# Seven slots of 120 rows in a Fourier and feed-forward kernel, with a regrouped first batch

### What does this kernel compute?

```python
def _attn_ref(x):                      # x: (4, 3008, 256) float32
    X = np.fft.fft(x, axis=1)
    X = np.fft.fft(X, axis=2)
    return X.real.astype(np.float32)

def _moe_ref(x, w_in, w_out):          # w_in: (256, 2048), w_out: (2048, 256)
    h = x @ w_in
    g = h * (1.0 / (1.0 + np.exp(-h)))
    return (g @ w_out).astype(np.float32)
```

### What does the change do?

The 32 values of n2 and the extra one (index 32) used to be 4 groups x 8 slots, with the extra one as 24 more rows of the first slots. Now 33 values lie in 5 groups x 7 slots of 120 rows each, padded with zeros to 35. A batch's second part of the 47-point transform has three slots instead of four. In the first batch the slots are worked in groups of 2, 2, 2 and 1: TensorE folds the sums and differences of the first two groups by accumulation, as it did for every slot, and VectorE does it for the last two groups (`corner_x`). The queue loads the first two slots of x before the 47-point table, all of `w_in` before the first scratch store, and both halves of `w_out` before the middle column's store. Six weight transforms (four odd, two even) stand before the first 64-point tile, with the middle column's steps between them; the middle column is now one product of 48 columns and one turning product. ScalarE rounds the quarters of `w_out` behind the gates of units 0, 1 and 2.

```diff
-GROUPS, SLOTS = 4, 8
-ROWS1 = K1 * GROUPS
-ROWS0 = ROWS1 + K1
+GROUPS, SLOTS = 5, 7
+ROWS = K1 * GROUPS
+N2_ROWS = GROUPS * SLOTS
 XBUF = 4
+PARTS = [(0, 4), (4, SLOTS)]
+FIRST_GROUPS = [(0, 2), (2, 4), (4, 6), (6, 7)]
+FOLDED_BY_PE = 2
+WEIGHTS = [(odd, q) for odd in (1, 0) for q in range(4)]
+EARLY_WEIGHTS = 6
...
-DFT47_AFTER = [18, 19, 30, 31]
+DFT47_AFTER = [18, 19, 28, 29]
...
-AM_SLOT, UM_FIRST_SLOT, UV_SLOT, UM_SLOT = SLOTS, SLOTS + 1, SLOTS + 2, SLOTS + 4
-FIRST_SLOT = SLOTS + 5
+GROUP_SLOT = [0, 1, 2, 4]
+AM_SLOT, UT_SLOT, UM_SLOT, UV_SLOT = 3, 5, 6, 7
+FIRST_SLOT = 9
...
             def load_x(b, c):
-                if not isinstance(b, int) or b or c >= XBUF:
+                if c >= XBUF:
                     sp.wait_ge(xs_ready, b * SLOTS + c - XBUF + 1)
-                n = ROWS0 if c == 0 else ROWS1
-                sp.dma_start(xin[0:n, c % XBUF], x[b, c, 0:n]).then_inc(x_loaded[c % XBUF], 16)
+                elif not isinstance(b, int):
+                    sp.wait_ge(xs_ready, b * SLOTS)
+                sp.dma_start(xin[:, c % XBUF].rearrange("p (h s) o d -> p h (s o d)", h=2),
+                             x[b, c].rearrange("h p n -> p h n")).then_inc(x_loaded[c % XBUF], 16)
...
             load_x(0, 0)
+            load_x(0, 1)
             sp.dma_start(dft47[:, :, :], dft47_t).then_inc(dft47_loaded, 16)
-            for c in range(1, SLOTS):
+            for c in range(2, SLOTS):
                 load_x(0, c)
-            sp.dma_start(fold[:, :, :, :], fold_t).then_inc(fold_loaded, 16)
             sp.dma_start(xm[:, :, :, :], x_mid).then_inc(xm_loaded, 16)
             sp.dma_start(mid47[:, :, :, :], mid47_t).then_inc(mid47_loaded, 16)
-            load_win(0)
-            store_a_first(0)
+            sp.dma_start(fold[:, :, :, :], fold_t).then_inc(fold_loaded, 16)
+            for q in range(4):
+                load_win(q)
             sp.dma_start(dft64[:, :, :], dft64_t).then_inc(dft64_loaded, 16)
-            load_win(1)
-            store_a_first(2)
-            load_win(2)
-            store_a_first(4)
-            load_win(3)
-            store_a_first(6)
+            sp.dma_start(ident[:, :], ident_t).then_inc(ident_loaded, 16)
+            for i in range(len(FIRST_GROUPS)):
+                store_a_first(i)
+            load_wout(0)
             load_a(0, 0)
-            sp.wait_ge(mid_row_ready, 4)
-            sp.dma_start(w_mid.rearrange("(a n) -> a n", a=1),
-                         mid_row[:, :, :].rearrange("a q n -> a (q n)")).then_inc(mid_row_stored, 16)
-            sp.wait_ge(mid_row_stored, 16)
-            sp.dma_start(e_mid[:, :], w_mid.rearrange("(f p) -> p f", p=P),
-                         allow_slow_non_contiguous=True).then_inc(e_mid_loaded, 16)
-            store_um(UM_FIRST_SLOT, slice(0, WIDTH[0]))
-            load_wout(0)
+            load_wout(1)
+            store_um()
+            store_w_mid()
             sp.wait_ge(um_stored, 16)
             load_mid(0, 0)
-            load_wout(1)
-            store_um(UM_SLOT, slice(WIDTH[0], COLS))
-            sp.wait_ge(um_stored, 32)
+            load_e_mid()
             load_mid(0, 1)
             load_mid(0, 2)
             load_a(0, 1, ring_slot(UV_SLOT + 1))
...
-        def even_odd_x(eng, ops, b, c):
-            n = rows(c)
-            eng.wait_ge(xs_ready, b * SLOTS + c + 1)
-            ops.tensor_tensor(xeo[0:n, c % 2, 0], xs[0:n, c % 2, 0:2], xs[0:n, c % 2, 2:4], ALU.add)
-            ops.tensor_tensor(xeo[0:n, c % 2, 1], xs[0:n, c % 2, 0:2], xs[0:n, c % 2, 2:4],
-                              ALU.subtract).then_inc(xeo_ready, 1)
+        def even_odd_x(eng, ops, b, c, n=1):
+            eng.wait_ge(xs_ready, b * SLOTS + c + n)
+            at, to = slice(c % 2, c % 2 + n), slice(c % 4, c % 4 + n)
+            ops.tensor_tensor(xeo[:, to, 0], xs[:, at, 0:2], xs[:, at, 2:4], ALU.add)
+            ops.tensor_tensor(xeo[:, to, 1], xs[:, at, 0:2], xs[:, at, 2:4], ALU.subtract).then_inc(xeo_ready, n)
+        def corner_x(eng, ops, b, c, n=1):
+            eng.wait_ge(xeo_ready, b * SLOTS + c + n)
+            lo, hi = (xeo[:, c % 4:c % 4 + n, :, i, :].rearrange("p i s d -> p s i d") for i in range(2))
+            ops.tensor_tensor(xc[:, 0:2, c:c + n], lo, hi, ALU.add)
+            ops.tensor_tensor(xc[:, 2:4, c:c + n], lo, hi, ALU.subtract).then_inc(xc_ready, n)
...
+            def dft47_table(kind, s, part):
+                return dft47[:, kind * 2 + s + 2 * (kind and part)]
             def dft47_part(b, q, half, used):
                 part, kind = q // 2, q % 2
-                n = rows(part * SLOTS // 2)
+                first, end = PARTS[part]
                 pe.wait_ge(freed[half], used)
-                pe.wait_ge(xc_ready, (b - 1) * SLOTS + part * (SLOTS // 2) + SLOTS // 2)
+                pe.wait_ge(xc_ready, b * SLOTS + end)
                 for s in range(2):
-                    at = kind * 2 + s
-                    last = nc.tensor.matmul(ring[0:ROWS1, half, s, :], dft47[0:n, at],
-                                            xc[part][0:n, at].rearrange("p i d -> p (i d)"),
+                    last = nc.tensor.matmul(ring[0:ROWS, half, s, 0:(end - first) * P], dft47_table(kind, s, part),
+                                            xc[:, kind * 2 + s, first:end].rearrange("p i d -> p (i d)"),
                                             start=True, stop=True)
                 last.then_inc(filled, 1)
-            def dft47_first(c, half, used):
-                n = rows(c)
-                pe.wait_ge(xeo_ready, c + 1)
-                if used is not None:
+            def dft47_first(i):
+                half, used, _, _ = ring_slot(GROUP_SLOT[i])
+                first, end = FIRST_GROUPS[i]
+                n = (end - first) * P
+                if GROUP_SLOT[i] >= 2:
                     pe.wait_ge(freed[half], used)
+                pe.wait_ge(xeo_ready if i < FOLDED_BY_PE else xc_ready, end)
                 for kind in range(2):
                     for s in range(2):
-                        at = kind * 2 + s
-                        dst = ring[0:ROWS1, half, 0, at * P:at * P + P]
-                        nc.tensor.matmul(dst, dft47[0:n, at], xeo[0:n, c % 2, s, 0], start=True, stop=False)
-                        last = nc.tensor.matmul(dst, dft47[0:n, at + 2 * kind], xeo[0:n, c % 2, s, 1],
-                                                start=False, stop=True)
+                        dst = ring[0:ROWS, half, kind, s * n:s * n + n]
+                        table = dft47_table(kind, s, int(first >= PARTS[1][0]))
+                        if i < FOLDED_BY_PE:
+                            nc.tensor.matmul(dst, table, xeo[:, first:end, s, 0], start=True, stop=False)
+                            last = nc.tensor.matmul(dst, dft47[:, 6 + s] if kind else table, xeo[:, first:end, s, 1],
+                                                    start=False, stop=True)
+                        else:
+                            last = nc.tensor.matmul(dst, table,
+                                                    xc[:, kind * 2 + s, first:end].rearrange("p i d -> p (i d)"),
+                                                    start=True, stop=True)
                 last.then_inc(filled, 1)
...
+            def dft64_mid():
+                half, used, _, _ = ring_slot(UT_SLOT)
+                am_half, _, am_read, _ = ring_slot(AM_SLOT)
+                pe.wait_ge(dft64_loaded, 16)
                 pe.wait_ge(freed[half], used)
-                for bank, j in enumerate(tiles):
-                    for i in range(PAIRS):
-                        at, n = pair_columns(j, i)
-                        last = nc.tensor.matmul(ring[0:BATCH, half, bank, at:at + n], am[:, :, j * PAIRS + i],
-                                                dft64[:, 0, P - n:P], start=True, stop=True)
-                last.then_inc(filled, 1)
+                pe.wait_ge(freed[am_half], am_read)
+                nc.tensor.matmul(ring[:, half, 0, 0:BATCH * K1 // 2], dft64[:, 0, :],
+                                 am[:, :, :].rearrange("p b k -> p (b k)"), start=True, stop=True).then_inc(filled, 1)
+            def turn_mid():
+                half, used, _, _ = ring_slot(UM_SLOT)
+                ut_half, _, ut_read, _ = ring_slot(UT_SLOT)
+                pe.wait_ge(ident_loaded, 16)
+                pe.wait_ge(freed[half], used)
+                pe.wait_ge(freed[ut_half], ut_read)
+                nc.tensor.matmul(ring[0:BATCH * K1 // 2, half, 0, 0:P], ut[:, :], ident[:, :],
+                                 start=True, stop=True).then_inc(filled, 1)
             pe.wait_ge(dft47_loaded, 16)
-            for c in range(SLOTS):
-                half, used, _, _ = ring_slot(c)
-                dft47_first(c, half, used if c >= 2 else None)
+            dft47_first(0)
+            dft47_first(1)
+            dft47_first(2)
+            dft47_mid(AM_SLOT)
+            dft47_first(3)
             pe.wait_ge(fold_loaded, 16)
```

(226 more changed lines are left out.)

74 lines of the change are left out of this document (25 added, 49 removed).

### What does the profiler show before the change?

One profiled execution on the slowest core, in us unless ns is written; L12 is line 12 of the kernel. 1 busy time (PEld: TensorE's weight loads), 2 busy tenths in 40 slices (PEclk: granted clock), 3 DMA queues, 4 the chain that ended last, 5 costly groups with the idle time before them and its releaser, 6 DMA issues.

```text
span 866.2 us, 11289 instructions
## 1 busy us (share of the span) xinstructions
PE 854.1 (99%) x3912; PEld 704.5 (81%) x3912; DVE 435.1 (50%) x660; ACT 435.4 (50%) x474; POOL 558.1 (64%) x321
## 2 busy tenths in 40 slices
PE   6999999999999999999999999999999999999998
PEld 6578878778888888878888887877888888888886
DVE  5375445455555455445545554545545545455552
ACT  2474554554554554555545446455455445545543
POOL 1169978845566996956555897875555555566563
PEclk9999999999999999999999999999999999999999
DMA  9651120030015103012005212003000101000101
GB/s 272 209 143 55 37 89 6 1 121 25 1 51 131 37 19 93 1 50 73 25 0 140 61 37 81 14 0 121 26 1 26 60 0 45 2 1 11 39 1 49
DMA packets 27410, 46.66 MB, mean 54 GB/s; under 512 B 4900, under 2 KB 15880, under 8 KB 27364
## 3 DMA queue, kind: packets, MB, share of 16 engines
q1 hardware_dynamic: 27365, 46.01, 17.7%
HBM read 27.34 MB, written 18.66 MB: 53 GB/s over the span
## 4 chain that ended last, share of the span: by engine, by line
PE 96%; DVE 2%; issue 1%; DMA 0%; ACT 0%; DVEq 0%; ACTq 0%
PE acc L485 20%; PE acc L491 20%; PE acc L487 20%; PE ring L454 10%; PE ring L455 10%; PE ring L456 10%; PE ring L416 2%; PE ring L449 2%; PE acc L505 1%; PE ring L431 1%; PE ring L432 1%; DMA xin<-x_dev 0%; PE ring L531 0%; DVE wo_lo L693 0%; DVE base L708 0%
## 5 line engine op out<-in xcount | busy, mean ns | idle before, releaser
L360 POOL TENSOR_TENSOR g_lo<-g,g_hi 128x1024 fp32r<-128x1024 f32 (+1 forms) x192 | 454.4, 2367 | 271.9 <-ACT g_hi L610 271.8
L608 ACT ACTIVATE g<-h 128x1024 f32<-128x1024 f32 (+1 forms) x192 | 200.5, 1044 | 384.9 <-DVE h L713 384.7
L708 DVE SCALAR_TENSOR_TENSOR base<-u_mid,e_mid,ring 128x512 f32<-128x512 f32 (+1 forms) x192 | 141.3, 736 | 321.2 <-PE ring L456 321.2
L491 PE MATMUL acc<-g_lo,wo_hi 128*128 128x512 f32 (+1 forms) x768 | 297.2, 387 | 0.0
L485 PE MATMUL acc<-g_hi,wo_hi 128*128 128x512 f32 (+1 forms) x768 | 297.1, 387 | 0.0
L487 PE MATMUL acc<-g_hi,wo_lo 128*128 128x512 f32 (+1 forms) x768 | 297.0, 387 | 0.0
L610 ACT ACTIVATE g_hi<-h 128x1024 fp32r<-128x1024 f32 (+1 forms) x192 | 197.1, 1027 | 0.0
L491 PEld LDWEIGHTS acc<-g_lo,wo_hi 128*128 128x128 f32 x768 | 144.5, 188 | 28.2
L485 PEld LDWEIGHTS acc<-g_hi,wo_hi 128*128 128x128 f32 x768 | 144.7, 188 | 27.8
L487 PEld LDWEIGHTS acc<-g_hi,wo_lo 128*128 128x128 f32 x768 | 144.3, 188 | 27.8
L712 DVE TENSOR_TENSOR h<-base,ring 128x512 f32<-128x512 f32 (+1 forms) x192 | 130.0, 677 | 19.4
(11 more groups left out here) (50 smaller groups left out, 471.8 us busy)
## 6 DMA issues: line engine op xcount, KB each, us to landing
xin<-x_dev SPq DMA_DIRECT2D x28, 384.0 KB, 5.0
out_t<-out_sb SPq DMA_DIRECT2D x32, 256.0 KB, 2.2
a_in<-a_scr SPq DMA_DIRECT2D x48, 128.0 KB, 2.3
a_scr<-a_out SPq DMA_DIRECT2D x12, 384.0 KB, 3.0
out_t<-out_sb SPq DMA_DIRECT2D x16, 241.0 KB, 3.6
win<-w_in SPq DMA_DIRECT2D x4, 512.0 KB, 5.9
wout<-w_out SPq DMA_DIRECT2D x2, 1024.0 KB, 6.9
u_mid<-mid_rows SPq DMA_DIRECT2D x8, 256.0 KB, 3.9
```

Source lines behind the costliest of these rows:

```text
L360: nc.gpsimd.tensor_tensor(g_lo[r % LAG][:, :, 0:WIDTH[j]], g[:, r % 2, :, 0:WIDTH[j]], g_hi[r % LAG][:, :, 0:WIDTH[j]].bitcast(f32), ALU.s ...
L491: last = nc.tensor.matmul(acc[:, a, 0:WIDTH[j]], wo_hi[:, f, w], g_lo[r % LAG][:, s, 0:WIDTH[j]], start=False, stop=f == FB - 1)
L608: nc.scalar.activation(g[:, r % 2, :, 0:WIDTH[j]], h[:, r % 2, :, 0:WIDTH[j]], ACT.Silu)
L708: nc.vector.scalar_tensor_tensor(base[:, r % 2, w], u_mid[j][:, :], e_mid[:, f:f + 1], ring[:, half, 0, w], ALU.mult, ALU.add).then_inc(ba ...
```

### How fast was the old version?

| what | value |
|---|---|
| median of 3 runs | 867.45 us (867.05 to 868.24) |
| the profiled execution | 867.98 us, span 866.2 us |
| TensorE (PE) busy | 854.1 us, 99% of the span |
| GpSimd (POOL) busy | 558.1 us, 64% |
| ScalarE (ACT) busy | 435.4 us, 50% |
| VectorE (DVE) busy | 435.1 us, 50% |
| granted TensorE clock, mean | 0.999 of full speed |
| moved by DMA | 46.66 MB, mean 54 GB/s |

### What happened to the run time?

Change in run time: +0.51%.

The changed kernel takes 871.92 us (median of 5 runs, 870.53 to 873.96) against 867.51 us (5 runs, 867.05 to 868.24): 1.0051 times, 95% interval 1.0036 to 1.0066. It is slower by half a per cent. The profiled execution took 870.53 us, the fastest of the five, so its trace shows only part of the difference: a span of 868.7 us against 866.2.

The account below looks back on a forecast made before the run. The prediction took TensorE to bound the kernel, busy 854.1 of 866.2 us. From 867.45 us it took 2.6 (loop) and 0.9 (first base) and added 2.9 (ScalarE and VectorE chain): 866.9 us, range 863.2 to 869.8.

Parts of the forecast that it names:

- the loop: In the three loop passes, eight fp32 products of the 47-point transform become four of 512 columns and four of 384: 2.6 us saved.
- the chain through ScalarE and VectorE: After the first base: the last w_out quarters follow the third gate, VectorE's three remaining splits precede the fourth unit; 2.9 us lost.
- the first base at 40.6 us: Before the gates: VectorE forms the first base at about 40.6 us against 41.50, a gain of 0.9 us.
- the queue as full until 37.4 us: Ahead of the middle row's store: some 10.9 MB, both w_out halves included, drain at 314 GB/s until 37.4 us.
- the strongest way to a slower end: Before the gates: the queue drains at 232 GB/s, the first base waits until about 44, TensorE idles; time 870 us.
- TensorE's own prologue: Before the loop: 4.3 and about 2.6 us shed, start some 2.5 us later; first gate unit about 4.5 us forward, arrival doubted.

### Why was the prediction wrong?

**The verdict.** I forecast no change, 866.9 us in a range up to 869.8, and measured 871.92. The main cause of the slower time is the order of the `w_out` work around the first gates: ScalarE rounds the quarters one gate later, and VectorE waits for them. With the old order put back the changed kernel took 868.1 us, with the new order alone the kernel before took 872.2, against 867.8 for the kernel before. My sum had this cost in it, at 2.9 us. It also had 3.5 us of gains from the rest of the change, 2.6 in the loop and 0.9 at the first base, and with the old order put back the rest measured 0.35 us slower than the kernel before. The gain at the first base is the part that did not come.

**Right: the loop.** Smaller products in three passes were to save 2.6 us; from the second tile's transform to the last product it went from 805.93 to 803.46 us, 2.47 less.

**Right in place and direction, its size partly by luck: the chain through ScalarE and VectorE.** I put 2.9 us on rounding the last `w_out` quarters behind the third gate. The stretch from the first base to the fourth join, VectorE's last step ahead of the fourth gate, grew from 14.51 to 17.71 us, 3.2 more. VectorE is the engine with hardly any slack there, 13.97 us busy of 14.51. Only 1.6 us of the 3.2 are its wait for that rounding; 0.6 more (0.9 instead of 0.3) is a wait for a weight rounding that a `w_out` quarter now precedes, and 0.9 is VectorE's splits of `w_out`, which take longer. I had named neither of these two.

**A part that I had not seen.** The four splits of `w_out` took 1,601 ns on average instead of 1,375. In the trace of the changed kernel three of them start while GpSimd subtracts a gate: the one that started at 55.97 us took 2.44 us, while GpSimd's subtraction ran from 55.08 to 57.33; the one after it, with GpSimd idle, took 1.21 us. Each of the three ended about 1.1 us after GpSimd's subtraction did, and so did the one split of the kernel before that started during a subtraction (1.86 us). The Trainium skill, "SBUF — State Buffer", section "Who interferes with whom", says that a VectorE instruction with two SBUF inputs contends with a GpSimd instruction that reads SBUF; the trace agrees.

**Wrong: the first base at 40.6 us.** The first base is VectorE's first step on unit 0; it needs the middle row and `e_mid` from the queue. This is the step that failed: I had it 0.9 us earlier than before (41.50), and it came 2.33 us later, at 43.83. I took the queue as full until 37.4 us and put 3.2 us behind that, of which 2.8 for the scattered load of `e_mid` and so 0.4 for the round trip of the middle row's store. The drain was nearly right: from 6.5 to 37.4 us the trace has 310 GB/s against the 314 that I assumed, although the queue's order has a wait in it (the scratch loads wait for the last scratch store, which took 5.29 us to land, and the second half of `w_out` was issued behind them, at 32.80). What came behind the drain was mis-sized, 6.4 us and not 3.2: the middle row's store of 24 KB, issued behind that half, landed at 39.5, 2.1 us after 37.4; another load was issued ahead of the one for `e_mid`, 0.4 us; and the load of `e_mid` took 3.9 us and not the 2.8 of before.

I had named a base at about 44 us as the strongest way to a slower end, with 870 us, and had ended my range at 869.8, below it. The base did come then, but not for the reason that I gave there, a drain at 232 GB/s; by those numbers it would have come near 45.7. What the late base costs by itself no run shows: with the middle row moved ahead of that half of `w_out` it came 1.87 us earlier in the trace, and the median stayed at 871.9 us.

**TensorE's own prologue did not get ahead either.** I reckoned that its savings alone would bring the first unit 4.5 us forward. Its first layer 1 product started at 39.56 us instead of 39.80 (timeline, before and then changed):

```profile
39.80 0.49 PE L454 MATMUL ring<-uv_hi,e_hi 128*128 128x482 f32 x1
```
```profile
39.56 0.45 PE L467 MATMUL ring<-uv_hi,e_hi 128*128 128x482 f32 x1 [1.40 <-DVE uv_lo L717]
```

It began at 8.99 instead of 6.53, as I had reckoned, and then waited where I had put nothing: 1.94 us for VectorE to fold the third group of slots, which had to wait for x, 0.49 us for the first tile's data, and 1.40 us for VectorE to split that tile. In the kernel before, sixteen of the middle column's small products had filled most of that last wait (0.46 us was left), so taking them away gave part of their time back as waiting. When the middle row was moved ahead of the `w_out` half, the base came at 41.96 us, where TensorE's layer 1 released it: with its transfers out of the way it was still later than 40.6, and than 41.50.

**Where the loop's 2.5 us went.** With the old order in the changed kernel the trace ends its last product 0.5 us before that of the kernel before, and the median is 868.1 against 867.8: the late base, 43.91 against 41.50, uses up what the loop saves. This is read from the traces and not shown by a run: moving the middle row forward on top of it gave 868.4 us, no gain in the median. Two of those ten runs took 864.8 and 865.2 us.

**What stays open.** I missed by 5.0 us. The first base (3.2), the chain (0.3) and the loop (0.1) make 3.7 of them, in the trace of a run that took 870.53 us; the median is 1.4 us above that run, the fastest of five, and the others were not traced. Candidates from other traces, not shown for those runs, are falls of the granted clock after waits, worth about a microsecond each in two traces, and a last store that landed 2.5 us later in two traces.

### What carries over to other kernels?

Before moving work off the bottleneck, find the stretch in which another engine has hardly any slack and look at the order of work on that engine and on the one that feeds it: here 3.2 us were lost on VectorE in a window of 15 us, while TensorE's busy time fell by 5.7. On one queue, a small store that someone waits for goes ahead of a large load that nobody waits for yet, but measure what it brings: here the store landed after 2.8 us instead of 6.2, the base moved 1.87 us until TensorE's own work released it, and the median did not move. Products taken off an engine give nothing where they had filled a wait. A wait that empties TensorE can cost more than itself: after one of 3.25 us the granted clock stood at 0.50, and the run lost 0.98 us more.

### What did the runs show of the hardware that I had not expected?

- With the new order in the kernel before, after a wait of 3.25 us, TensorE's granted clock stood at 0.50 for some three microseconds, and the run took 0.98 us longer from there to its last product. In the changed kernel's own trace the clock stood at 0.50 from 51 to 57 us as well, but there TensorE still reached the fourth join early and waited 0.49 us for it, so that dip cost nothing that the trace shows.
- The last output store of 256 KB took 2.0 to 2.6 us to land in four of the traces and 4.5 us in two. In those two a 16 KB packet on the instruction queue q8 falls into the time in which that store lands; in two of the others it comes about four microseconds before that store is issued, and in two none lies in the last ten. Whether it holds up the store was not tried.
